# Scaling the experts' outputs by a transposed share in place of scaling the probabilities, in a fused attention and mixture-of-experts kernel

**Profile.** One profiled execution on the slowest core, in us unless ns is written; L12 is line 12 of the kernel. 1 busy time (PEld: TensorE's weight loads), 2 busy tenths in 40 slices (PEclk: granted clock), 3 DMA queues, 4 the chain that ended last, 5 costly groups with the idle time before them and its releaser, 6 DMA issues.

```text
span 808.9 us, 13053 instructions
## 1 busy us (share of the span) xinstructions
PE 688.4 (85%) x5160; PEld 515.6 (64%) x5160; DVE 613.9 (76%) x1234; ACT 396.5 (49%) x723; POOL 0.2 (0%) x4
## 2 busy tenths in 40 slices
PE   0025737999999988999999898999999999999998
PEld 0024636876656676876656677876657788776575
DVE  4999996899888756799988766799888765541463
ACT  6503055533757644533757653533766424333465
POOL 0000000000000000000000000000000000000000
PEclk9999577999999987999999998999999999999999
DMA  8384452410028461410018561410026540000001
GB/s 326 163 233 118 119 143 55 156 40 0 1 72 226 135 177 41 156 40 1 0 59 228 150 173 41 158 39 1 0 79 184 152 112 10 0 1 1 0 22 40
DMA packets 95837, 73.84 MB, mean 91 GB/s; under 512 B 10912, under 2 KB 87968, under 8 KB 95136
## 3 DMA queue, kind: packets, MB, share of 16 engines
q1 hardware_dynamic: 95776, 73.01, 30.0%
HBM read 49.34 MB, written 23.65 MB: 90 GB/s over the span
## 4 chain that ended last, share of the span: by engine, by line
PE 46%; DVE 33%; DMA 10%; ACT 5%; issue 3%; SPq 3%; DVEq 0%; ACTq 0%
PE wide L1371 6%; DVE cv L1010 5%; PE wide L1342 5%; PE wide L1390 4%; PE wide L1267 4%; PE wide L1332 4%; DVE m L839 3%; DMA out_dram<-h 3%; PE wide L1425 3%; PE wide L1366 3%; DMA heads_dram<-araw 3%; PE bank L1441 2%; PE wide L1279 2%; DMA heads<-heads_dram 2%; DVE heads L1014 2%
## 5 line engine op out<-in xcount | busy, mean ns | idle before, releaser
L1332 PE MATMUL wide<-x_hi_lo,win_hi 128*128 128x384 f32 x384 | 109.0, 353 | 1.5 <-DVE x_hi_lo L972 1.5
L1342 PE MATMUL wide<-heads,wout 128*128 128x384 f32 x256 | 89.6, 493 | 5.8 <-DVE heads L1014 5.8
L1267 PE MATMUL wide<-heads 96*128 96x128 f32 x384 | 58.9, 317 | 26.0 <-DMA heads<-heads_dram 26.0
L1010 DVE SCALAR_TENSOR_TENSOR cv<-h,wconv,cv 128x768 f32<-128x768 f32 x64 | 64.8, 1013 | 12.9 <-ACT cv L595 11.1
L1267 PEld LDWEIGHTS wide<-heads 96*128 96x128 f32 x384 | 54.7, 226 | 31.0 <-DMA heads<-heads_dram 27.5
L1050 DVE TENSOR_REDUCE nmax<-wide 128x1 f32<-128x768 f32 (+2 forms) x96 | 55.2, 616 | 24.7 <-PE wide L1399 24.6
L1332 PEld LDWEIGHTS wide<-x_hi_lo,win_hi 128*128 128x128 f32 x384 | 69.9, 188 | 6.1 <-issue 3.4
L1342 PEld LDWEIGHTS wide<-heads,wout 128*128 128x128 f32 x256 | 46.9, 189 | 37.7 <-DVE heads L1014 11.7
L1254 PE MATMUL wide<-ident,heads 96*128 96x96 f32 x160 | 20.6, 284 | 55.9 <-DMA heads<-heads_dram 55.9
L1390 PE MATMUL wide<-attn 64*128 64x512 f32 (+3 forms) x256 | 65.0, 482 | 2.3 <-ACT attn L618 2.3
L590 ACT ACTIVATE h<-wide 128x384 f32<-128x384 f32 x64 | 29.8, 491 | 71.4 <-DVE heads L1014 40.2
(11 more groups left out here) (138 smaller groups left out, 1389.4 us busy)
## 6 DMA issues: line engine op xcount, KB each, us to landing
heads<-heads_dram SPq DMA_DIRECT2D x96, 192.0 KB, 3.6
araw<-a_in SPq DMA_DIRECT2D x12, 768.0 KB, 6.6
araw<-qk_in SPq DMA_DIRECT2D x12, 768.0 KB, 6.7
heads_dram<-m SPq DMA_DIRECT2D x24, 384.0 KB, 2.8
heads_dram<-araw SPq DMA_DIRECT2D x24, 384.0 KB, 3.2
v<-v_in SPq DMA_DIRECT2D x4, 1536.0 KB, 6.8
out_dram<-h SPq DMA_DIRECT2D x24, 192.0 KB, 4.2
wout<-w_out_t SPq DMA_DIRECT2D x1, 1536.0 KB, 12.0
```

The lines of the kernel that those rows point to most:

```text
L1010: STT(cb, hb[:, tap:tap + S], wconv[:, mt, tap:tap + 1], cb, ALU.mult, ALU.add).then_inc(s_c, 1)
L1267: last = MM(low[2 + quad][:, hh * P:(hh + 1) * P], k_of(c, hd), q_of(c, hd), start=True, stop=True)
L1332: last = MM(low[u % 2][:, 0:NT], w[:, k, mt * P:(mt + 1) * P], xs[:, k, n * NT:(n + 1) * NT], start=(k == 0 and part == 0), stop=(k == KT ...
L1342: last = MM(mlp_bank[u][:, 0:NT], wout[:, mt, k * P:(k + 1) * P], hgate(mt)[:, n * NT:(n + 1) * NT], start=(mt == 0), stop=(mt == MT - 1))
```

**Starting point.**

- time, median of 3 runs: 806.02 us (804.79 to 809.63)
- profiled execution, span: 808.9 us
- TensorE matmul busy: 688.4 us (85%)
- TensorE weight load busy: 515.6 us (64%)
- VectorE busy: 613.9 us (76%)
- ScalarE busy: 396.5 us (49%)
- chain that ended last: PE 46%, DVE 33%, DMA 10%, ACT 5%

**Reference program.**

```python
def _attn_ref(q, k, v, a_re, a_im):  # B=4, H=8, S=768, D=48
    ...
    for t in range(S):
        ar, ai = (a_re_n[:, :, t, :, None], a_im_n[:, :, t, :, None])
        new_re = ar * S_re - ai * S_im
        new_im = ar * S_im + ai * S_re
        kv = np.einsum('bhd,bhe->bhde', k[:, :, t], v[:, :, t])
        S_re, S_im = (new_re + kv, new_im)
        y[:, :, t] = np.einsum('bhd,bhde->bhe', q[:, :, t], S_re)

def _moe_ref(x, w_in, conv_w, w_out):  # d_model 384, d_ff 1024
    h = np.maximum(x @ w_in, 0.0)
    ...
    gate = 1.0 / (1.0 + np.exp(-conv_out))
    return (h * gate @ w_out)

def _moe2_ref(x, w_gate, wq, wk, wv, wo):  # E=4 experts, Hd=64, 2 chosen per token
    ...
    for e in range(E):
        q = x @ wq[e]
        k = x @ wk[e]
        v = x @ wv[e]
        scores = scale * (q @ k.transpose(0, 2, 1))
        scores = np.where(causal, -1000000000.0, scores)
        scores = scores - scores.max(-1, keepdims=True)
        a = np.exp(scores)
        a /= a.sum(-1, keepdims=True) + 1e-09
        ye = a @ v @ wo[e]
        for kk in range(K):
            mask = topk[:, :, kk] == e
            out += mask[..., None] * w[:, :, kk:kk + 1] * ye
```

**Modification.** The exponentials are transposed as ScalarE writes them. The row sums of a pair of query tiles are kept together; once the pair's four slots are done, VectorE takes their reciprocals and multiplies them by the gates, each expert's share repeated over its 64 features. TensorE transposes these shares (two 128 x 128 blocks a side) into the free half of the PSUM bank that holds the experts' outputs. VectorE multiplies oT by them in place, and TensorE multiplies the result with wo.

```diff
--- before.py
+++ after.py
@@ -135,7 +135,7 @@
         gate = sb("gate", [P, NC, E])
         ssum = sb("ssum", [P, NC])
         nmax = sb("nmax", [P, SLOTS, 2])
-        zsum = sb("zsum", [P, SLOTS, 2])
+        zsum = sb("zsum", [P, PAIRS, 2, E])
 
         w_re = W[:, 0:N]
         w_im = W[:, N:2 * N]
@@ -166,6 +166,9 @@
         o += 2 * NC * E * E
         rank = h[:, 0, o:o + NC * E].rearrange("p (c i) -> p c i", c=NC)
         assert o + NC * E <= S + 1
+        o = 1 + 4 * P
+        assert o + E * HD <= S + 1 and 2 * SHORT + PROBT * KEYS + E * HD <= xs.shape[1]
+        share = [h[:, 0, o:o + E * HD], xs[:, xs.shape[1] - E * HD:]]
 
         mask_parts = attn[:, attn.shape[1] - 4 * P:]
         xT = heads[:, 0:KT * S].rearrange("p (k s) -> p k s", k=KT)
@@ -277,7 +280,9 @@
         s_nm = sem("row_negmax")
         s_e = sem("probs")
         s_zz = sem("row_sum_steps")
-        s_ps = sem("probs_scaled")
+        s_sr = sem("row_shares")
+        s_gt = [sem("shares_transposed_long"), sem("shares_transposed_short")]
+        s_os = [sem("expert_out_scaled_long"), sem("expert_out_scaled_short")]
         s_pt = sem("probs_transposed")
         s_pc = sem("probsT_copied")
         s_o = [sem("expert_out_long"), sem("expert_out_short")]
@@ -629,10 +634,10 @@
                 if t >= 2:
 
                     act.wait_ge(s_pt, SLOTS * b + t - 1)
-                n = keys(t, side)
+                n, e = keys(t, side), expert(t, side)
                 nc.scalar.activation(prob[side][:, t % 2, 0:n], slot_scores(t, side), ACT.Exp,
                                      bias=nmax[:, t, side:side + 1],
-                                     accum_out=zsum[:, t, side:side + 1]).then_inc(s_e, 1)
+                                     accum_out=zsum[:, t // E, side, e:e + 1]).then_inc(s_e, 1)
 
             def copy_probs(b, t):
                 act.wait_ge(s_pt, SLOTS * b + t + 1)
@@ -1050,20 +1055,30 @@
                 dve.tensor_reduce(nmax[:, t, side:side + 1], slot_scores(t, side), AXX, ALU.max,
                                   negate=True).then_inc(s_nm, 1)
 
-            def row_sums(b, t):
-
-                z = zsum[:, t, :]
-                dve.wait_ge(s_e, 2 * SLOTS * b + 2 * t + 2)
+            def row_shares(b, pair):
+
+
+                z, n = zsum[:, pair], PAIRS * b + pair
+                dve.wait_ge(s_e, 2 * SLOTS * b + 2 * E * (pair + 1))
                 dve.tensor_scalar(z, z, 1e-9, None, ALU.add).then_inc(s_zz, 1)
-                dve.wait_ge(s_zz, 2 * (SLOTS * b + t) + 1)
+                dve.wait_ge(s_zz, 2 * n + 1)
                 dve.reciprocal(z, z).then_inc(s_zz, 1)
-
-            def scale_probs(b, t, side):
-                i, e = query_tile(t, side), expert(t, side)
-                dve.wait_ge(s_zz, 2 * (SLOTS * b + t) + 2)
-                row = prob[side][:, t % 2, 0:keys(t, side)]
-                dve.tensor_scalar(row, row, zsum[:, t, side:side + 1], gate[:, i, e:e + 1],
-                                  ALU.mult, ALU.mult).then_inc(s_ps, 1)
+                dve.wait_ge(s_zz, 2 * n + 2)
+                for side in range(2):
+                    if pair:
+                        dve.wait_ge(s_gt[side], n)
+                    TT(share[side].rearrange("p (e d) -> p e d", e=E),
+                       z[:, side, :].unsqueeze(2).broadcast_to([P, E, HD]),
+                       gate[:, query_tile(E * pair, side), :].unsqueeze(2).broadcast_to([P, E, HD]),
+                       ALU.mult).then_inc(s_sr, 1)
+
+            def scale_out(b, pair, side):
+
+
+                n = PAIRS * b + pair + 1
+                dve.wait_ge(s_gt[side], n)
+                dve.wait_ge(s_oe[side], n)
+                TT(oT[:, side, :], oT[:, side, :], out_bank[side][:, 2 * P:4 * P], ALU.mult).then_inc(s_os[side], 1)
 
             def main(b):
                 more = b + 1 < B
@@ -1130,9 +1145,6 @@
                     row_max(b, 0, side)
                 if more:
                     inverse(b + 1, 1)
-                row_sums(b, 0)
-                for side in range(2):
-                    scale_probs(b, 0, side)
                 if more:
                     qk_products(b + 1, 0, 1)
                 for side in range(2):
@@ -1141,10 +1153,12 @@
                     for side in range(2):
                         if t + 2 < SLOTS:
                             row_max(b, t + 2, side)
-                    if t + 1 < SLOTS:
-                        row_sums(b, t + 1)
-                        for side in range(2):
-                            scale_probs(b, t + 1, side)
+                    if t % E == E - 1:
+                        row_shares(b, t // E)
+                    if t > E and t % E == 1:
+                        scale_out(b, t // E - 1, 0)
+                    if t > E and t % E == 2:
+                        scale_out(b, t // E - 1, 1)
                     if more:
                         if t in (0, 1):
                             qk_product(b + 1, 0, 0, 1 - t)
@@ -1167,6 +1181,8 @@
                     qk_products(b + 1, UNITS - 1, 1)
                 if b + 2 < B:
                     gate_sumsq(b + 2, 1)
+                for side in range(2):
+                    scale_out(b, PAIRS - 1, side)
                 if more:
                     qk_products(b + 1, UNITS - 1, 0)
 
@@ -1419,7 +1435,7 @@
 
                     pe.wait_ge(s_pc, SLOTS * b + t)
                 for side in range(2):
-                    pe.wait_ge(s_ps, 2 * SLOTS * b + 2 * t + side + 1)
+                    pe.wait_ge(s_e, 2 * SLOTS * b + 2 * t + side + 1)
                     dst = wide[2][:, span(t, side)]
                     for j in range(query_tile(t, side) + 1):
                         last = nc.tensor.transpose(dst[:, j * P:(j + 1) * P],
@@ -1443,8 +1459,18 @@
                                   start=(j == 0), stop=(j == i))
                 last.then_inc(s_o[side], 1)
 
+            def spread_shares(b, pair, side):
+
+
+
+                pe.wait_ge(s_sr, 2 * (PAIRS * b + pair) + side + 1)
+                for r in range(E // 2):
+                    last = nc.tensor.transpose(out_bank[side][:, (2 + r) * P:(3 + r) * P],
+                                               share[side][:, r * P:(r + 1) * P], ident[:])
+                last.then_inc(s_gt[side], 1)
+
             def final(b, pair, side):
-                pe.wait_ge(s_oe[side], PAIRS * b + pair + 1)
+                pe.wait_ge(s_os[side], PAIRS * b + pair + 1)
                 for r in range(E // 2):
                     last = MM(out_bank[side][:, 0:DM], oT[:, side, r * P:(r + 1) * P], wo[:, r, :],
                               start=(r == 0), stop=(r == E // 2 - 1))
@@ -1483,6 +1509,8 @@
                     if t + 2 < SLOTS:
                         expert_scores(b, t + 2)
                     transpose_probs(b, t)
+                    if t >= E and t % E < 2:
+                        spread_shares(b, t // E - 1, t % E)
                     if t > E and t % E == 1:
                         final(b, t // E - 1, 0)
                     if t > E and t % E == 2:
@@ -1497,6 +1525,7 @@
                     transpose_k(b + 1, 0, 1)
                     scores(b + 1, 0)
                 for side in range(2):
+                    spread_shares(b, PAIRS - 1, side)
                     expert_out(b, SLOTS // 2 - 1, side)
                 if more:
                     gain(b + 1, 0)
```

**Predicted.** TensorE was taken to bound the experts' attention, leaving nothing to win in the last batch. 806.0 - 6 (lighter VectorE) + 6.2 (transposes) + 3.5 (added wait) + 0.4 (program end) gave 810.1 us; predicted 810, between 803 and 816.

**After the run.** New time over old: 1.0069, so slower.

The changed kernel took 812.95 us (median of 10 runs, 810.11 to 817.6) against 805.53 us (median of 10) for the kernel before: a ratio of 1.0069, with a 95% interval of 1.0035 to 1.0103. In a later comparison it was 1.0101 (1.0063 to 1.0138). It is slower by some 0.9%, 5.6 to 8.1 us.

The account below looks back on a forecast made before the run.

Parts of the forecast that it names:

- TensorE sets the stage, so the lighter VectorE can return little: Experts' attention: VectorE about 10 us lighter per batch returns at most 2.5 us in each of three batches, likelier -6 us.
- The transposes cost 6.2 us, none hides: Experts' attention, TensorE: 12 added transposes a batch take 1.6 us, 6.2 us over four batches, all of it showing.
- tail: End of the program: one added product on VectorE, some 0.4 us.
- The added wait costs 3.5 us: Loop's output product: TensorE stands about 0.5 us for VectorE's scaling on each of four products a batch; 3.5 us summed.
- The way to a faster kernel: Stores and next batch's q and k move forward, row maxima no longer late: 802 or 797 us; over 1% faster: 0.07.

**Why the prediction was right, and where its sum was off.**

Forecast were 810 us, 803 to 816, and most likely a difference within 1%. Measured were 812.95 us, 0.69% slower (0.35% to 1.03%); a second comparison gave 1.01% (0.63% to 1.38%), on the edge of that 1%. The range was 13 us wide and held although one term of the sum was twice what was forecast.

The main cause: the experts' stage belongs to TensorE, and the change put VectorE between the experts' outputs and TensorE's output product, behind two row maxima. The output product now stands 6.2 us for VectorE, where TensorE had no idle time before it. With the scaling products moved ahead of the row maxima, and nothing else, the time from the first transpose of probabilities to the last output product, summed over the batches, fell from 194.4 to 187.2 us, and the kernel from 1.0069 to 0.9959 of the kernel before. With one edit of the DMA queue in both, the same move took it from 1.0012 to 0.9952.

Point by point:

- **TensorE sets the stage, so the lighter VectorE can return little.** Right. Leaving the row-sum steps and the scaling out of the kernel before, with nothing added, brought 6.0 us (0.9926), and nothing in the last batch, where the time from the first to the last transpose of probabilities (the slots) stayed at 36.2 us. The forecast had -6 us. The interval of 3.2 to 8.7 us allows that; the closeness is partly luck, since the forecast spread it evenly over three batches. The third gave back 0.7 us, the length of TensorE's one wait for the scaled rows in it. The rest came back in the first two, where ScalarE's output copy waits in the kernel before (4.3, 6.7 and 6.9 us in three traces) for a store that is queued behind VectorE's work, and TensorE for the copy (2.3, 4.7 and 4.9 us). With the scaling left out TensorE's wait was 0.9 us.
- **The transposes cost 6.2 us, none hides.** Right in size where TensorE is always busy: alone, added to the kernel before, they cost 1.5 us in the last batch, against 1.6 forecast. "None hides" was wrong: without them the changed kernel's slots in the last batch shrank only from 39.8 to 39.4 us, because they fill part of the wait. The time from the first transpose to the last output product, over the batches, is 187.2 us in the changed kernel with the scaling products first. That is 6.9 us above the kernel with the scaling left out and nothing added (180.3 us); the forecast for transposes and tail together was 6.6 us.
- **The added wait costs 3.5 us.** This is the term that was mis-sized: it cost 7.2 us. The mechanism was as described, two row maxima and a product against a run of transposes. Only three products a batch have row maxima ahead of them, not four; before them TensorE is idle for 0.44, 0.66 and 0.44 us in the last batch, and, in either order of VectorE's work, for 0.10 us before the fourth, so 0.5 us for each was about right. What was missing is that the gap costs more than the idle time. The first instruction of the product starts 0.72, 0.93 and 0.72 us after the one before it, where it starts 0.11 us after it when nothing is waited for, and each of these products then takes 0.10 us longer to the start of the next work. That makes 2.3 us a batch, of which 1.5 us is idle time, and the slots of the last batch show 2.4 us (39.8 against 37.4 us). The forecast also took something off for waits that TensorE would have had anyway. That holds in the first batch alone, where the move of the scaling products saved only 0.4 us, because two waits for ScalarE (0.99 and 0.82 us) came in its place; in the other three batches it saved 2.2 to 2.4 us.
- **The sum.** Taken apart with the measured stretches it is -7.4 us for VectorE's removed work (187.7 us, the mean of three traces of before, to 180.3), +6.9 us for transposes and tail, and +7.2 us for the wait: 6.7 us, inside the measured 5.6 to 8.1 us. The three terms are steps from one kernel to the next, so they add up to the distance of the changed kernel from the kernel before whatever each of them is; the first rests on the first two batches, in which single traces scatter by up to 3.9 us. The forecast's own sum was 4.1 us. VectorE itself became 8.6 us lighter a batch, where about 10 had been forecast.
- **The way to a faster kernel, by stores and loads that move forward.** The waits for stores did become shorter, which is part of the -7.4 us. For the next attention stages no gain could be shown. They scatter between 39.9 and 51.7 us in three traces of the kernel before, and with their DMA chain cut in both kernels by an edit of the queue's order the distance stayed at about 7 us (1.0012 against 0.9926).

What stays open: the transposes alone, added to the kernel before, gave no difference in the whole (0.9988, 0.9954 to 1.0022), though the last two batches show 1.5 and 1.6 us. The queue edit brought some 6 us in the kernel before and in the changed kernel, and nothing that can be seen in the changed kernel with the scaling products first (0.9952 after 0.9959).

**What to carry to other kernels.**

When a multiplication is moved from a wide tensor to a smaller one further down, look at what stands ahead of it on its engine when the consumer needs it. Here the consumer was the engine that sets the stage, and the new instruction's place in VectorE's order was worth 7.2 us, as much as leaving all of the removed VectorE work out had returned (6.0 us). With that one place put right the same change is a gain: 0.9959 of the kernel before (0.993 to 0.9988).

A lighter engine pays only where its lateness is passed on. In the last batch it was not, and nothing came back; in the third it was by one wait of 0.7 us for the scaled rows, and in the first two also by a store queued behind VectorE's work. Moving a wait on the DMA queue is another matter and another place: with the wait for the batch's last output stores put behind the next loads, and nothing else, the kernel before took 799.86 us, less than any other kernel here, while ScalarE still waited 5.5 us for the queued stores. That edit acts on the loads at the start of the next attention stage.

**What the runs showed of the hardware.**

**A transposing matmul is not a matmul with a diagonal.** With the scaled identity as the moving operand, seven 128 x 128 fp32 blocks took 1.76 us in 14 instructions, against 0.91 us in seven for the transposes: 0.25 against 0.13 us each. The Trainium skill, "TensorE: Matmul & The Clock Gate", section "Terms", says that the transpose mode is 4x faster for FP32, without saying what it is compared with. These streams show a factor of 1.9 against a matmul with a diagonal.

**A short gap on TensorE costs more than its length.** At a granted clock of 1.00, TensorE's idle time before an output product was 0.44 us, but that product started 0.72 us after the last transpose instead of 0.11 us, 0.61 us later, and then took 1.49 instead of 1.39 us until the next work started: 0.71 us for 0.44 us of idle time shown.

**The same stage of the same kernel takes 39.9, 46.4 or 51.7 us.** The three traces of the kernel before are of executions with spans of 804.9, 808.9 and 815.4 us. This is the second attention stage in the longest of them, where it took 51.7 us (window, length, busy of PE, PEld, DVE, ACT, POOL, granted clock, DMA):

```profile
291.00:297.00 6.00, 6.00 (x86) 5.08 (x82) 3.39 (x6) 3.87 (x7) 0.00 (x0) 1.00 0.68 214
297.00:303.00 6.00, 2.79 (x44) 2.53 (x37) 3.74 (x6) 2.14 (x3) 0.00 (x0) 0.83 0.70 172
303.00:309.00 6.00, 6.00 (x40) 4.45 (x38) 2.95 (x5) 0.98 (x2) 0.00 (x0) 0.50 0.00 0
309.00:315.00 6.00, 6.00 (x70) 5.36 (x70) 3.70 (x9) 0.94 (x3) 0.00 (x0) 0.54 0.01 3
315.00:321.00 6.00, 3.15 (x38) 2.31 (x36) 3.36 (x7) 5.89 (x7) 0.00 (x0) 1.00 0.50 131
321.00:327.00 6.00, 5.90 (x67) 5.30 (x68) 3.27 (x6) 0.59 (x2) 0.00 (x0) 0.53 0.01 3
```

TensorE is idle for half of the window from 297 us, and the granted clock in the next is 0.50, its lower level of 1.2 GHz; the same again from 315 us. Over the stage the clock was 0.74 here, 0.91 in the trace with 39.9 us and 0.85 in that with 46.4 us. A difference of a few microseconds between two single traces of such a stage says nothing of a change. In the last batch, where VectorE prepares nothing for a next one, the attention stage took 33.6 us in all three traces.
